# First span driven by the sigmoid's complement and rounded in halves, and two spans of 496 pairs in the second batch

### What is the reference?

```python
sig = 1.0 / (1.0 + np.exp(-f_logit))
f = lower_bound + (1.0 - lower_bound) * sig
for t in range(S):
    h = f[:, t] * h + (1.0 - f[:, t]) * x[:, t]
    y[:, t] = h
...
h = y.reshape(B * S, D) @ w_in
g = np.where(h >= 1, h, np.where(h <= -1, 0.0, (h + 1) ** 2 / 4))
return g @ w_out
```

### Which lines change?

In the first span the sigmoid is taken of the negated logit, s' = 1 - sigmoid. VectorE makes the drive (1 - lb) * s' * x directly from s', and ScalarE makes f = 1 + (lb - 1) * s' beside it, into the buffer of g, which is not yet in use; the scan now adds the drive where it subtracted. The even tokens of the second channel group are rounded in two halves of 240 columns, the first of them after the first half of the scan. The high and low parts of the first block of w_out are made before the first window and not in it. In the second batch the last two spans have 496 pairs each, where there were one of 512 and one of 480; the first batch has its spans as before.

```diff
-FULL, SHORT = 512, 480
+FULL, FIRST_SHORT, LAST_SHORT = 512, 480, 496
...
 def width(q):
-    return SHORT if q in (0, SPANS - 1) else FULL
+    if q == 0:
+        return FIRST_SHORT
+    return LAST_SHORT if q in (SPANS - 1 - BATCH, SPANS - 1) else FULL
...
+        def first_gate(k):
+            return g[:, 2 * k:2 * k + 2].rearrange("p n c -> p (n c)")
...
             def forget_half(k, n):
...
-                nc.scalar.activation(gate[:, k, cols], gate[:, k, cols], ACT.Sigmoid).then_inc(sigmoid_ready, 1)
+                nc.scalar.activation(gate[:, k, cols], gate[:, k, cols], ACT.Sigmoid,
+                                     scale=-1.0).then_inc(sigmoid_ready, 1)
                 act.wait_ge(sigmoid_ready, 2 * k + n + 1)
-                act.wait_ge(one_minus_ready, 1)
-                nc.scalar.activation(gate[:, k, cols], gate[:, k, cols], ACT.Identity, bias=lb[:, k:k + 1],
-                                     scale=one_minus_lb[:, k:k + 1]).then_inc(f_ready, 1)
+                act.wait_ge(one_minus_ready, 2)
+                nc.scalar.activation(first_gate(k)[:, cols], gate[:, k, cols], ACT.Identity, bias=1.0,
+                                     scale=lb_minus_one[:, k:k + 1]).then_inc(f_ready, 1)
+
+            def first_e1_high(n):
+                cols = width(0) // 2
+                act.wait_ge(y_ready, 3 + n)
+                nc.scalar.copy(terms_hi[0][:, E1, n * cols:(n + 1) * cols],
+                               y[:, 1, 2 * n * cols:2 * (n + 1) * cols:2]).then_inc(
+                                   y_terms_hi_ready if n else first_e1_hi_ready, 1)
...
@@ ScalarE, first_window(j)
-                out_high(j)
+                if j:
+                    out_high(j)
...
@@ ScalarE, before the first window
             forget_half(1, 1)
-            even_high(0, slice(1, 2))
+            first_e1_high(0)
+            out_high(0)
+            first_e1_high(1)
             odd_high(0)
             blocks_high(1)
...
@@ VectorE
-            def drive_half(k, n):
+            def first_drive(k, n):
                 cols = slice(n * width(0), (n + 1) * width(0))
+                dve.wait_ge(sigmoid_ready, 2 * k + n + 1)
                 dve.wait_ge(x_first[k][n], 16)
-                negated_input(k, cols, 2 * k + n + 1, 1)
+                nc.vector.scalar_tensor_tensor(out=y[:, k, cols], in0=gate[:, k, cols], scalar=one_minus_lb[:, k:k + 1],
+                                               in1=y[:, k, cols], op0=ALU.mult,
+                                               op1=ALU.mult).then_inc(drive_ready, 1)
+
+            def first_scan(k, n):
...
+                dve.wait_ge(f_ready, 2 * k + n + 1)
+                dve.wait_ge(drive_ready, 2 * k + n + 1)
...
+                nc.vector.tensor_tensor_scan(y[:, k, at], first_gate(k)[:, at], y[:, k, at], start, ALU.mult,
+                                             ALU.add).then_inc(y_ready, 1)
+
+            def first_e1_low(n):
+                cols = width(0) // 2
+                if n:
+                    dve.wait_ge(y_terms_hi_ready, 2)
+                else:
+                    dve.wait_ge(first_e1_hi_ready, 1)
+                half = nc.vector.tensor_tensor(terms_lo[0][:, E1, n * cols:(n + 1) * cols],
+                                               y[:, 1, 2 * n * cols:2 * (n + 1) * cols:2],
+                                               terms_hi[0][:, E1, n * cols:(n + 1) * cols].bitcast(f32), ALU.subtract)
+                half.then_inc(y_terms_ready if n else first_e1_lo_ready, 1)
...
@@ VectorE, first_window(j)
-                out_low(j)
+                if j:
+                    out_low(j)
...
@@ VectorE, before the first window
+            nc.vector.tensor_scalar(lb_minus_one[:], lb[:], 1.0, -1.0, ALU.mult, ALU.add).then_inc(one_minus_ready, 1)
...
             for n in range(2):
-                drive_half(0, n)
-                scan(0, 0, n)
+                first_drive(0, n)
+                first_scan(0, n)
             blocks_low(0)
             even_low(0, slice(0, 1))
-            drive_half(1, 0)
-            scan(0, 1, 0)
+            first_drive(1, 0)
+            first_scan(1, 0)
             odd_zero_low()
-            drive_half(1, 1)
-            scan(0, 1, 1)
-            even_low(0, slice(1, 2))
+            first_drive(1, 1)
+            first_scan(1, 1)
+            for n in range(2):
+                first_e1_low(n)
             odd_low(0)
             save(0)
             blocks_low(1)
+            out_low(0)
```

More of the change, by code:

```diff
@@ L45, in first_token @@
 def first_token(q):
-    n = q // BATCH
-    return 2 * FULL * n - (2 * (FULL - SHORT) if q % BATCH == 0 and n else 0)
+    return sum(2 * width(p) for p in range(q % BATCH, q, BATCH))
 def recurrence_then_ffn(nc, x, f_logit, lower_bound, w_in, w_out, out):
@@ L67, in recurrence_then_ffn @@
         one_minus_lb = sbuf("one_minus_lb", [P, KT], f32)
+        lb_minus_one = sbuf("lb_minus_one", [P, KT], f32)
         carry = sbuf("carry", [P, BATCH, KT], f32)
@@ L121, in recurrence_then_ffn @@
         one_minus_ready = sem("one_minus_ready")
+        first_e1_hi_ready = sem("first_e1_hi_ready")
+        first_e1_lo_ready = sem("first_e1_lo_ready")
         sigmoid_ready = sem("sigmoid_ready")
@@ L269, in forget_half @@
             def forget_half(k, n):
+                cols = slice(n * width(0), (n + 1) * width(0))
                 act.wait_ge(f_first[k][n], 16)
-                cols = slice(n * width(0), (n + 1) * width(0))
-                nc.scalar.activation(gate[:, k, cols], gate[:, k, cols], ACT.Sigmoid).then_inc(sigmoid_ready, 1)
+                nc.scalar.activation(gate[:, k, cols], gate[:, k, cols], ACT.Sigmoid,
+                                     scale=-1.0).then_inc(sigmoid_ready, 1)
                 act.wait_ge(sigmoid_ready, 2 * k + n + 1)
-                act.wait_ge(one_minus_ready, 1)
-                nc.scalar.activation(gate[:, k, cols], gate[:, k, cols], ACT.Identity, bias=lb[:, k:k + 1],
-                                     scale=one_minus_lb[:, k:k + 1]).then_inc(f_ready, 1)
+                act.wait_ge(one_minus_ready, 2)
[7 more added lines that the diff above has]
+                                   y_terms_hi_ready if n else first_e1_hi_ready, 1)
             def sigmoid(q, k):
@@ L535, in negated_input @@
                                                op0=ALU.subtract, op1=ALU.mult).then_inc(drive_ready, steps)
-            def drive_half(k, n):
+            def first_drive(k, n):
                 cols = slice(n * width(0), (n + 1) * width(0))
+                dve.wait_ge(sigmoid_ready, 2 * k + n + 1)
                 dve.wait_ge(x_first[k][n], 16)
-                negated_input(k, cols, 2 * k + n + 1, 1)
+                nc.vector.scalar_tensor_tensor(out=y[:, k, cols], in0=gate[:, k, cols], scalar=one_minus_lb[:, k:k + 1],
+                                               in1=y[:, k, cols], op0=ALU.mult,
+                                               op1=ALU.mult).then_inc(drive_ready, 1)
+            def first_scan(k, n):
+                cols = width(0)
+                at = slice(n * cols, (n + 1) * cols)
+                dve.wait_ge(f_ready, 2 * k + n + 1)
+                dve.wait_ge(drive_ready, 2 * k + n + 1)
+                if n:
+                    dve.wait_ge(y_ready, 2 * k + 1)
+                    start = y[:, k, cols - 1:cols]
+                else:
+                    start = carry[:, 0, k:k + 1]
+                nc.vector.tensor_tensor_scan(y[:, k, at], first_gate(k)[:, at], y[:, k, at], start, ALU.mult,
+                                             ALU.add).then_inc(y_ready, 1)
+            def first_e1_low(n):
+                cols = width(0) // 2
+                if n:
+                    dve.wait_ge(y_terms_hi_ready, 2)
+                else:
+                    dve.wait_ge(first_e1_hi_ready, 1)
[3 more added lines that the diff above has]
+                half.then_inc(y_terms_ready if n else first_e1_lo_ready, 1)
             def forget_tile(q, k):
```

### What did one profiled run look like?

How to read it: one execution, slowest core, us unless ns; L and a number is a source line. 1 busy time by engine, 2 the same in 40 slices (tenths; PEclk the granted TensorE clock), 3 DMA queues, 4 the chain that set the end, 5 groups by cost and what they waited for, 6 DMA issues and landing times.

```text
span 998.7 us, 12877 instructions
## 1 busy us (share of the span) xinstructions
PE 990.8 (99%) x4376; PEld 820.4 (82%) x4376; DVE 865.9 (87%) x1304; ACT 874.2 (88%) x1543; POOL 0.2 (0%) x4
## 2 busy tenths in 40 slices
PE   8999999999999999999999999999999999999998
PEld 5888788888888888888888888888888888888887
DVE  6998988989898898898898989889898888888775
ACT  6988989988988988998998998898899899888886
POOL 0000000000000000000000000000000000000000
PEclk8999999999999999999999999999999999999999
DMA  7202101200200210210120021021021012000100
GB/s 243 79 11 55 71 1 43 85 1 21 86 21 1 85 43 1 84 43 1 43 85 1 4 81 43 1 85 43 1 63 65 1 39 83 1 1 1 43 1 39
DMA packets 14433, 42.37 MB, mean 42 GB/s; under 512 B 1568, under 2 KB 4640, under 8 KB 14368
## 3 DMA queue, kind: packets, MB, share of 16 engines
q1 hardware_dynamic: 14224, 41.56, 12.4%
q10 hardware_dynamic: 144, 0.00, 0.0%
HBM read 29.10 MB, written 12.45 MB: 42 GB/s over the span
## 4 chain that ended last, share of the span: by engine, by line
PE 96%; ACT 2%; DVE 1%; issue 1%; DMA 0%; SPq 0%; ACTq 0%; DVEq 0%
PE acc L833 17%; PE acc L834 17%; PE acc L832 17%; PE chain L832 9%; PE chain L833 8%; PE chain L834 8%; PE cross L833 4%; PE cross L834 4%; PE cross L832 4%; PE side L832 2%; PE side L833 2%; PE side L834 2%; DMA w_in_near<-w_in_pairs 0%; ACT g L342 0%; ACT gate L280 0%
## 5 line engine op out<-in xcount | busy, mean ns | idle before, releaser
L833 PE MATMUL acc<-g_lo,w_out_hi 128*128 128x512 f32 (+1 forms) x768 | 297.4, 387 | 0.0
L832 PE MATMUL acc<-g_hi,w_out_lo 128*128 128x512 f32 (+1 forms) x768 | 297.4, 387 | 0.0
L834 PE MATMUL acc<-g_hi,w_out_hi 128*128 128x512 f32 (+1 forms) x768 | 297.4, 387 | 0.0
L663 DVE TENSOR_TENSOR g_lo<-g,g_hi 128x512 fp32r<-128x512 f32 (+1 forms) x384 | 261.5, 681 | 8.5 <-ACT g_hi L367 0.5
L367 ACT CAST g_hi<-g 128x512 fp32r<-128x512 f32 (+1 forms) x384 | 235.1, 612 | 37.1 <-DVE g L648 31.5
L360 ACT ACTIVATE g<-g 128x512 f32<-128x512 f32 (+1 forms) x384 | 240.6, 626 | 3.9
L648 DVE SCALAR_TENSOR_TENSOR g<-g,h 128x512 f32<-128x512 f32 (+1 forms) x264 | 180.8, 685 | 45.8 <-ACT g L360 42.8
L342 ACT ACTIVATE g<-h 128x512 f32<-128x512 f32 (+1 forms) x264 | 162.9, 630 | 28.0 <-DVE h L623 25.6
L832 PEld LDWEIGHTS acc<-g_hi,w_out_lo 128*128 128x128 f32 x768 | 144.1, 188 | 29.1 <-issue 0.2
L833 PEld LDWEIGHTS acc<-g_lo,w_out_hi 128*128 128x128 f32 x768 | 144.1, 188 | 28.7
L834 PEld LDWEIGHTS acc<-g_hi,w_out_hi 128*128 128x128 f32 x768 | 144.1, 188 | 28.6
(11 more groups left out here) (71 smaller groups left out, 931.3 us busy)
## 6 DMA issues: line engine op xcount, KB each, us to landing
gate<-f_logit_chunks SPq DMA_DIRECT2D x20, 512.0 KB, 3.8
y<-x_chunks SPq DMA_DIRECT2D x20, 512.0 KB, 4.2
out_chunks<-result SPq DMA_DIRECT2D x10, 1024.0 KB, 4.3
w_out_f<-w_out_pairs SPq DMA_DIRECT2D x8, 256.0 KB, 4.9
w_in_near<-w_in_pairs SPq DMA_DIRECT2D x10, 128.0 KB, 4.7
gate<-f_logit_chunks SPq DMA_DIRECT2D x4, 240.0 KB, 4.3
y<-x_chunks SPq DMA_DIRECT2D x4, 240.0 KB, 4.6
out_chunks<-result SPq DMA_DIRECT2D x1, 960.0 KB, 5.1
```

The source lines that it names most:

```text
L663: nc.vector.tensor_tensor(g_lo[:, t, 0:cols], g[:, t, 0:cols], g_hi[:, t, 0:cols].bitcast(f32), ALU.subtract).then_inc(g_lo_ready[t], 1)
L832: nc.tensor.matmul(dst, w_lo, v_hi, start=start, stop=False, skip_group_check=more)
L833: nc.tensor.matmul(dst, w_hi, v_lo, start=False, stop=False, skip_group_check=more)
L834: return nc.tensor.matmul(dst, w_hi, v_hi, start=False, stop=stop, skip_group_check=more)
```

### How long did it take before?

| what | before |
|---|---|
| time, median of 3 runs | 999.58 us (999.52 to 999.77) |
| the profiled execution: its own time, its span | 1000.44 us, 998.7 us |
| PE busy | 990.8 us (99%) |
| ACT busy | 874.2 us (88%) |
| DVE busy | 865.9 us (87%) |
| chain of waits that ended last | PE 96%, ACT 2%, DVE 1%, issue 1% |

### Faster or slower?

Run time stayed within half a per cent, down by 0.17%.

The kernel took 997.81 us in the median of 22 runs, against 999.50 us for 22 runs of the kernel before on the same chip: a ratio of 0.9983, with a 95% interval of 0.9977 to 0.9989. On another chip, in 11 runs against 33, the same kernel took 998.09 us against 999.29 us, a ratio of 0.9989 (0.9980 to 0.9998). So the kernel is faster, by 1.7 us on one chip and 1.2 us on the other; the intervals of the ratios allow 1.1 to 2.3 us and 0.2 to 2.0 us.

A forecast was written before the change was run, and what follows sets the result against it. TensorE was taken as the bound, busy 990.8 of 998.7 us. Earlier restart 0.5, half the clock's gain 0.6, widths 0.7, less 0.1 for the tail: 1.7 us saved, so 997.9 us, range 996.4 to 999.6.

The forecast's parts named there:

- the earlier drive: First span: first-channel scans start some 0.7 us sooner; second-group scans stay, the last ending at 14.9 us.
- half casts and subtractions: Second channel group's rounding: 240 columns, about 0.4 us each; TensorE resumes near 15.8 us, 0.5 us sooner.
- the stretch at the low clock: After TensorE's idle, to 22.4 us: halving the 6.1 us stretch gains 1.3 us more, chance one half; 0.6 us counted.
- making the w_out halves sooner: First span: moving the first w_out halves takes 0.6 us from ScalarE where this would stall; not in the sum.
- the widths: Last two spans: 720 matmuls at 496 columns for 360 at 512 and 360 at 480; 0.7 us counted.
- a straight line: Matmul time linear between 480 and 512 columns: 720 at 496 cost what 360 and 360 cost.
- a full column's price: Below 512 columns each costs a 2.4 GHz column, 0.42 ns: 219.5 ns at 496, 1.6 us less in all.
- the tail: End of the kernel: the longer last evacuation and store cost 0.1 us.

The follow-up runs named there:

- the start alone: Kernel after, with the old widths put back: 999.02 us, ratio 0.9999 to the kernel before; on the second chip 998.82 us, ratio 0.9996.

### Why was the prediction right, and where only its sum was?

The main causes are three, of which two are at the start. The last two spans of 496 columns in place of one of 512 and one of 480 save 0.9 us of TensorE's time: between the first copy of results and the first one of the last span 885.4 us pass with the old widths in each of five traces, and 884.4 to 884.6 us with the new in each of five. Making the first w_out halves sooner saves 0.5 us: with them back in the window the whole change took 998.57 us, where it took 998.09 us beside it, and in the traces the first product with w_out starts at 21.00 us and not at 20.48 us, 6.0 and 5.5 us behind the last cast. The even tokens rounded in halves save 0.45 us: from the start of the last cast of the second channel group to the first product with w_out 6.46 us pass with the whole start as before, 6.45 us with only the drive from the complement, and 6.00 us when the halves are added to it. Against this stand 0.1 us of a longer tail and 0.35 us more outside of the span. That is 0.9 + 0.5 + 0.45 - 0.1 - 0.35 = 1.4 us; the two comparisons of the whole measured 1.7 and 1.2 us. Why the first lies above the sum is open: the clocks of the 22 runs of the kernel before on that chip are not known, and five of them took over 1000 us, which fits a low clock without showing it.

- Forecast: the earlier drive lets the first group's scans start 0.7 us sooner and moves nothing else, since ScalarE's queue sets the second group's scans. This held: with the complement alone the first scan starts 0.67 us sooner, the last one no sooner than the loads make it from run to run, and the kernel took 999.31 us against 999.06 us. As a side effect the forget gate of 480 columns, now with one pointer operand and an immediate in place of two pointers, took 0.70 us in the trace after and 0.79 us in that of before. This agrees with the Trainium skill, page "ScalarE: Activation LUTs", section "What ACT_TABLE_LOAD costs", by which each pointer operand adds about 93 ns to an activation.
- Forecast: half casts and subtractions of 0.4 us bring TensorE back 0.5 us sooner. The trace shows 0.41 us for each, and from the start of the last cast to the restart 0.91 us in place of 1.37 us. The step held.
- Forecast: TensorE's shorter wait would halve the stretch at the low clock, 1.3 us at a chance of one half, so 0.6 us. This is the step that failed. It was sized from one profiled execution, as if the clock fell in each. In that pair of traces it weighed more than forecast: the first copy of results came at 106.39 us where the clock had been at 0.51 and 0.50 from 15.6 to 22.4 us, and at 105.26 us in a trace of another kernel with the same start and no fall, 1.1 us apart (1.2 us, as the scan had ended 0.07 us later in the second). But of 66 later runs of the kernel before, on the two chips of the experiments, only 10 showed a mean clock of 0.998 or less; with the new start and its shorter wait it was 13 of 66, so the change did not make the fall rarer; and with TensorE's waits filled, so that the clock stayed up, the kernel took 999.36 us against 999.06 us. In these medians the term is nearly nothing, and the 1.2 us of the profiled pair is luck of the draw. The same kernel stood at 0.997 in one run and at 1.000 in most. That fits the Trainium skill, page "TensorE: Matmul & The Clock Gate", section "What's actually happening", by which the moment of the clock's switch depends on the phase in which the kernel's first matmul meets a count of the chip that does not restart with the kernel; no run here shows the phase.
- Forecast, in one sentence and not in the sum: making the w_out halves sooner takes 0.6 us from ScalarE where this would stall. It should have been a term of its own, since a cast in front of the first g_hi lies on the path to TensorE's first product with w_out. It measured 0.5 us and filled the place of the clock's term in the sum. The total of 1.7 us was thus right with one term too many and one missing, and that the two are of a size is luck.
- Forecast: 0.7 us of the widths, half of the way between a straight line and a full column's price. (Half is 0.8 us; 0.7 us was counted.) Measured: 0.9 us. The mechanism is as forecast: the pace falls by more from 512 to 496 columns than from 496 to 480. The prices were read from 13 and 50 matmuls; over 300 and more they are 226.7 ns at 512 columns and 216.7 ns at 480. At 496 columns most matmuls take 220.0 ns, 0.42 ns a column less than at 512, which is the full column's price of the forecast; over 720 of them this would be worth 1.2 us, where the forecast had 1.6 us. It measured less because the pace isn't even: in the first of the two spans 290 matmuls took 221.1 ns each. The Trainium skill, page "TensorE: Matmul & The Clock Gate", section "Wait — 56ns, not 53.3ns?", gives columns over 2.4 GHz plus 2.5 ns, and by it the widths would have changed nothing. The traces are 11 to 14 ns above that rule and not on a line, and the measurement decides.
- Forecast: 0.1 us for the tail. The last two copies of VectorE stand 2.72 us apart, 2.62 us before. It held.
- Not forecast: the time outside of the span, 1.81 us before (66 runs on two chips) and 2.15 us after in the medians. With the start alone it took back 0.35 us of the 0.8 us by which the median span fell (997.5 to 996.7 us). What makes it is open.

The profiled pair, before and after, counts up as well. Its executions differ by 1000.44 - 997.73 = 2.7 us: 1.2 of the clock, 0.45 of the halves, 0.5 of w_out, 0.2 of loads that happened to land sooner (the last cast at 14.74 us and not 14.93 us), 0.9 of the widths, less 0.1 of the tail and 0.4 outside of the span. That is 2.75 us, and 1.2 + 0.2 of it are not the change's.

### What carries over to other kernels?

Before a stretch at the low clock is priced, look how often it comes: the profiled execution is one draw, and the mean granted clock of each run tells it from the rest. Where a pipeline starts, give every cast in front of the first product its own term, also one that serves a later product; half a microsecond of preparation in the queue is half a microsecond of the end as long as TensorE has no other work to go on with. And where TensorE is the bound, divide a remainder evenly among the tiles if the time of a matmul at the middle width lies under the straight line between the two widths: the gain is small (0.9 us of 1000), and it cost 0.1 us at the tail.

### What did the runs show of the hardware that was not expected?

- At full clock the matmuls of three-pass float32 products start every 216.7 ns at 480 columns (329 matmuls of the kernel before), 220.0 ns at 496 (50 matmuls of the kernel after, 220.3 ns over 329) and 226.7 ns at 512 (300 matmuls of the kernel before): 0.21 ns a column over the lower 16 and 0.42 ns over the upper 16, if the 220.0 ns are taken.
- An engine that gets ahead runs into loads that it never waited for: with the start alone, ScalarE came to the second span's gate before its load had landed, at 24.73 us, and stood for 0.56 us, and TensorE stood for 0.5 us later in that execution. In the traces of the kernel after and of the widths alone it did not wait there.
- The VectorE drive of 480 columns took 0.71 to 0.72 us with a pointer operand and two multiplications, 0.65 to 0.66 us with an immediate, a subtraction and a multiplication; on ScalarE the change of the operands went the other way, 0.79 to 0.70 us.
- The time outside of the first and the last instruction is not the same for each build: 1.78 to 1.82 us with the old start, 2.02 us with the complement, 2.15 to 2.18 us with all of the new start or all but the w_out move. The cause is open.
